# Clustered attention and two mixers: two of twelve probability tiles turned by DMA instead of TensorE

**Trace summary.** One profiled execution on the slowest core, in us unless ns is written; L12 is line 12 of the kernel. 1 busy time (PEld: TensorE's weight loads), 2 busy tenths in 40 slices (PEclk: granted clock), 3 DMA queues, 4 the chain that ended last, 5 costly groups with the idle time before them and its releaser, 6 DMA issues.

```text
span 642.5 us, 10502 instructions
## 1 busy us (share of the span) xinstructions
PE 636.0 (99%) x3866; PEld 565.0 (88%) x3866; DVE 348.6 (54%) x562; ACT 285.4 (44%) x511; POOL 214.2 (33%) x131
## 2 busy tenths in 40 slices
PE   8999999999999999999999999999999999999998
PEld 7767767776776777999999999999989999999997
DVE  6778787787878765632033033123398556651142
ACT  6777777777767763143012013013657145510010
POOL 5574535153448384553030032000464400060000
PEclk8999999999999999999999999999999999999999
DMA  6498665857555422431020010100540220000022
GB/s 224 94 220 191 166 136 132 200 110 190 113 150 116 118 33 67 123 99 66 0 34 17 1 33 17 49 0 1 164 131 1 46 69 1 2 0 1 12 88 98
DMA packets 43343, 53.20 MB, mean 83 GB/s; under 512 B 28368, under 2 KB 32464, under 8 KB 43312
## 3 DMA queue, kind: packets, MB, share of 16 engines
q1 hardware_dynamic: 43312, 52.77, 32.9%
HBM read 24.15 MB, written 3.15 MB: 42 GB/s over the span
## 4 chain that ended last, share of the span: by engine, by line
PE 92%; DVE 4%; ACT 2%; issue 1%; DMA 1%; POOL 0%; POOLq 0%; DVEq 0%
PE ps L573 19%; PE ps L575 19%; PE ps L574 19%; PE ps L630 10%; PE ps L648 10%; PE ps L618 6%; PE ps L619 5%; DVE turn L1441 1%; PE ps L656 1%; PE ps L594 1%; DMA stage<-tok_r_dram 1%; PE ps L609 1%; DVE neg_max L1263 0%; ACT tok_r_s L931 0%; PE ps L745 0%
## 5 line engine op out<-in xcount | busy, mean ns | idle before, releaser
L966 ACT ACTIVATE prob<-ps,neg_max 128x768 f32<-128x768 f32 x96 | 86.4, 900 | 35.0 <-DVE neg_max L1263 34.9
L1263 DVE TENSOR_REDUCE neg_max<-ps 128x1 f32<-128x768 f32 x96 | 90.5, 950 | 13.0 <-PE ps L619 12.3
L1085 ACT ACTIVATE g_s<-ps 128x384 fp32r<-128x384 f32 x48 | 23.6, 492 | 139.4 <-PE ps L575 139.4
L575 PE MATMUL ps<-u_s,ch_s 128*128 128x384 f32 (+1 forms) x256 | 85.5, 334 | 0.0
L573 PE MATMUL ps<-u_s,ch_s 128*128 128x384 f32 (+1 forms) x256 | 85.5, 334 | 0.0
L574 PE MATMUL ps<-u_s,ch_s 128*128 128x384 f32 (+1 forms) x256 | 85.5, 334 | 0.0
L630 PE MATMUL ps<-ident,prob 128*128 128x128 f32 x576 | 84.0, 275 | 0.2 <-DVE pt L1273 0.2
L630 PEld LDWEIGHTS ps<-ident,prob 128*128 128x128 f32 x576 | 67.9, 141 | 15.8 <-ACT prob L966 6.0
L618 PE MATMUL ps<-ka,qa 128*128 128x384 f32 x192 | 73.7, 384 | 0.3 <-ACT prob L966 0.2
L649 PE MATMUL ps<-pt,v_s 128*64 128x384 f32 x192 | 68.8, 494 | 0.0
L648 PE MATMUL ps<-pt,v_s 128*64 128x384 f32 x192 | 68.7, 494 | 0.0
(11 more groups left out here) (164 smaller groups left out, 1335.3 us busy)
## 6 DMA issues: line engine op xcount, KB each, us to landing
stage<-ch_dram SPq DMA_DIRECT2D x9, 768.0 KB, 5.1
qa<-pair_s SPq DMA_DIRECT2D x30, 192.0 KB, 3.0
ka<-pair_s SPq DMA_DIRECT2D x30, 192.0 KB, 4.0
raw<-q_dram SPq DMA_DIRECT2D x8, 384.0 KB, 3.3
raw<-k_dram SPq DMA_DIRECT2D x8, 384.0 KB, 4.7
v_s<-v_dram SPq DMA_DIRECT2D x16, 192.0 KB, 2.4
out_dram<-act_u SPq DMA_DIRECT2D x16, 192.0 KB, 1.9
qb<-pair_s SPq DMA_DIRECT2D x15, 192.0 KB, 3.4
```

The lines of the kernel that those rows point to most:

```text
L575: return pe.matmul(o, a_hi, b_hi, start=False, stop=stop)
L966: act.activation(prob[:, s % 2, :].rearrange("p (c k) -> p c k", c=2), ps[:, 2 * (s % 2):2 * (s % 2) + 2, 0:HS], ACT.Exp, bias=neg_max[:, ...
L1263: dve.tensor_reduce(neg_max[:, s % 12:s % 12 + 1], ps[:, slot:slot + 2, 0:HS], AX.XY, ALU.max, negate=True).then_inc(s_max, 1)
```

**Old kernel.**

| what | value |
|---|---|
| time, median of 3 | 644.7 us (643.99 to 645.86) |
| profiled execution | 644.24 us, span 642.5 us |
| TensorE busy | 636.0 us, 99% |
| TensorE busy in the stretches 50 to 250 us | all of it, granted clock 1.00 |
| VectorE, ScalarE, GpSimd busy, 100 to 150 us | 40.6, 36.5, 22.6 us |
| DMA share, 100 to 150 us | 0.62 |
| one middle pair, by TensorE's products with the centroids | 130.98 to 158.97 us |
| GpSimd's start of two pairs | 131.88 and 159.32 us |
| issue of the one-hot rows in between | 148.44 and 149.04 us |

**Computes.**

```python
# q, k, v: 2 x 8 x 768 x 64; centroids: 8 x 16 x 64
mask = q_assign[:, :, :, None] == k_assign[:, :, None, :]   # argmax cluster of each row
scores = np.where(mask, scale * (q @ k.T), -1e9)
attn = exp(scores - max); attn /= attn.sum() + 1e-9
x = (attn @ v)                                  # B, S, 512
# then a token/channel MLP mixer on x, and a second mixer with cos/sin phases
u = x + h.T;  x2 = u + relu(u @ w_ch1) @ w_ch2
y = w_tok_r @ (x2 * cos(x2 @ w_theta)) + w_tok_i @ (x2 * sin(x2 @ w_theta))
out = (x2 + y) + relu((x2 + y) @ w_ch)
```

**Patch.** Tiles 3 and 9 of pairs 1 to 6 (`turned`) no longer pass through TensorE. ScalarE writes them to `prob_x`, GpSimd copies them into 16-bit halves, the SP queue transposes these by DMA, and GpSimd joins the halves into `pt`. The SP queue's order changes: the q and k loads and the one-hot rows of the first head are issued before tile 9's transposition, and `turn_x` comes after that, a pair later than before and only for pairs 2 and up. The splitting of some weights moves from pair 0 to pair 1 and from the last pairs to after them, and a few of TensorE's, ScalarE's and VectorE's steps change places.

```diff
+TURNED = (3, 9)
+def turned(p, s):
+    return s % 12 in TURNED and not in_first(p, s) and not in_last(p)
...
+            def turn_tile(p, s):
+                n = turned_tiles(p, s)
+                sp.wait_ge(s_p_halves, n + 1)
+                if n:
+                    sp.wait_ge(s_pt_x, n)
+                sp.dma_start_transpose(p_halves_t, p_halves).then_inc(s_p_halves_t, 16)
...
+                if not first:
+                    turn_tile(p, 3)
                 sp.wait_ge(s_score, 12 * p + 6)
                 stack(p + 1, 0)
-                if 0 < p <= DT + 1:
-                    turn_x(p - 1)
-                sp.wait_ge(s_pv, 4 * p + 2)
-                load_v(p + 1, 0)
-                oh_in(p + 1, 0)
                 if not last:
                     sp.wait_ge(s_sims, p + 3)
                     load_qk(p + 2)
+                oh_in(p + 1, 0)
+                if not first:
+                    turn_tile(p, 9)
+                sp.wait_ge(s_pv, 4 * p + 2)
+                load_v(p + 1, 0)
+                if 1 < p <= DT + 1:
+                    turn_x(p - 2)
+                if p == NP - 2:
+                    turn_x(DT)
                 sp.wait_ge(s_score, 12 * p + 12)
                 stack(p + 1, 1)
                 oh_in(p + 1, 1)
...
+            def split_tile(p, s):
+                n = turned_tiles(p, s)
+                pool.wait_ge(s_exp, 12 * p + s + 1)
+                if n:
+                    pool.wait_ge(s_p_halves_t, 16 * n)
+                pool.tensor_copy(p_halves.rearrange("p (h n) -> p h n", h=2),
+                                 prob_x.bitcast(U16).rearrange("p (n h) -> p h n", h=2)).then_inc(s_p_halves, 1)
...
+            def join_tile(p, s):
+                half, t = s // HT % 2, s % HT
+                pool.wait_ge(s_p_halves_t, 16 * (turned_tiles(p, s) + 1))
+                pool.wait_ge(s_pv, 4 * p + s // HT - 1)
+                pool.tensor_copy(pt[:, half, :, t * P:(t + 1) * P].bitcast(U16).rearrange("p k (q h) -> p h k q", h=2),
+                                 p_halves_t.rearrange("p (h k) q -> p h k q", h=2)).then_inc(s_pt_x, 1)
...
+                for i in range(2):
+                    pool.tensor_tensor(pair_s[:, i, 1, :], raw[:, i, :], pair_s[:, i, 0, :],
+                                       ALU.subtract).then_inc(s_qk_split, 1)
+                    if i == 0 and not first:
+                        split_tile(p, 3)
+                if 2 < p <= DT + 2:
+                    join_x(p - 3)
+                if not first:
+                    join_tile(p, 3)
+                if 1 < p <= DT + 1:
+                    split_x(p - 2)
...
+                for n in weights:
+                    weights_hi(n)
+                if not first:
+                    split_tile(p, 9)
+                for n in weights:
+                    weights_lo(pool, n)
+                if scaled and not weights:
                     scale_q(p + 2)
                     centroids_of(p + 2)
+                if not first:
+                    join_tile(p, 9)
...
@@ weighted_v @@
+                if turned(p, after - 3):
+                    pe.wait_ge(s_pt_x, turned_tiles(p, after))
...
@@ TensorE, pair @@
-                transposed(p, 0, 3)
-                transposed(p, 1, 3)
+                if first or last:
+                    transposed(p, 0, 3)
+                    transposed(p, 1, 3)
```

More of the change, by code:

```diff
@@ L44, with in_first, in_last, pe_tiles @@
 HALF_PI = 1.5707963267948966
+TURNED = (3, 9)
+ON_PE = tuple(s for s in range(12) if s not in TURNED)
+def in_first(p, s):
+    return isinstance(p, int) and p == 0 and s < 12
+def in_last(p):
+    return isinstance(p, int) and p == NP - 1
+def turned(p, s):
+    return s % 12 in TURNED and not in_first(p, s) and not in_last(p)
+def pe_tiles(p, s):
+    if in_first(p, s):
+        return s
+    if in_last(p):
+        return len(ON_PE) * p + len(TURNED) + s
+    return len(ON_PE) * (p + s // 12) + len(TURNED) + sum(x < s % 12 for x in ON_PE)
+def turned_tiles(p, s):
+    return len(TURNED) * (p + s // 12 - 1) + sum(x < s % 12 for x in TURNED)
+def prob_slot(p, s):
+    return s % 2 if in_first(p, s) or in_last(p) else ON_PE.index(s % 12) % 2
 def clustered_mixer(nc, q, k, v, cent, tok1, tok2, ch1, ch2, theta_w, tok_r, tok_i, ch, out):
@@ L175, in clustered_mixer @@
         s_pt = [sem("s_pt0"), sem("s_pt1")]
+        s_p_halves = sem("s_p_halves")
+        s_p_halves_t = sem("s_p_halves_t")
+        s_pt_x = sem("s_pt_x")
         s_pv = sem("s_pv")
@@ L273, in weights_lo @@
             eng.tensor_tensor(lo, stage_ap(n), hi, ALU.subtract).then_inc(w_split[n], 1)
+        spare = x2_tok.reshape([P, NT * DM])
+        prob_x = spare[:, 0:S]
+        p_halves = spare[:, S:2 * S].bitcast(U16)
+        p_halves_t = spare[:, 2 * S:3 * S].bitcast(U16).rearrange("p (b q) -> p b q", q=P)
         slots = [x2_tok.reshape([P, NT * DM])[:, i * S:(i + 1) * S].bitcast(U16) for i in range(4)]
@@ L333, in turn_x @@
                     sp.wait_ge(s_x_rows, p)
+                if p == DT + 1:
+                    sp.wait_ge(s_pt_x, 2 * (NP - 2))
                 if p == NP - 1:
@@ L357, in _ @@
             pair(0, first=True)
+            for p in range(1, NP - 2):
+                pair(p)
             load_weights(W_CH1[0])
             load_weights(W_CH1[1])
-            for p in range(1, NP - 2):
-                pair(p)
             pair(NP - 2, last=True)
@@ L365, in _ @@
             load_weights(W_CH1[2])
-            turn_x(5)
-            turn_x(6)
             load_weights(W_CH1[3])
-            turn_x(7)
+            for p in range(DT + 1, NP):
+                turn_x(p)
             def token_major(n):
@@ L442, in split_first, with weights_hi @@
                                        ALU.subtract).then_inc(s_qk_split, 1)
[L444 to L454, removed]
+            def split_tile(p, s):
[5 more added lines that the diff above has]
+                                 prob_x.bitcast(U16).rearrange("p (n h) -> p h n", h=2)).then_inc(s_p_halves, 1)
+            def weights_hi(n):
+                hi, _, _, t, w = chunks[n]
+                pool.wait_ge(s_stage[n % 2], 16 * (n // 2 + 1))
+                rounded(hi, stage_ap(n), [P, t, w]).then_inc(w_split[n], 1)
+            def join_tile(p, s):
[4 more added lines that the diff above has]
+                                 p_halves_t.rearrange("p (h k) q -> p h k q", h=2)).then_inc(s_pt_x, 1)
             def split_x(p):
@@ L475, in join_x, with pair @@
                                  x_turned(p).rearrange("p (h s t) c -> p h s (t c)", h=2, s=2)).then_inc(s_x_rows, 1)
[L477 to L486, removed]
-                    split_x(DT)
-                for n in weights[0:1]:
-                    split_weights(n)
-                if scaled:
+            def pair(p, first=False, scaled=True, weights=()):
+                if not first:
+                    pool.wait_ge(s_stack[0], 96 * p)
+                pool.wait_ge(s_stack[1], 96 * p + 96)
+                rounded(pair_s[:, 1, 0, :], raw[:, 1, :], [P, S]).then_inc(s_qk_split, 1)
+                pool.wait_ge(s_qk_c, p + 1)
+                rounded(pair_s[:, 0, 0, :], raw[:, 0, :], [P, S]).then_inc(s_qk_split, 1)
+                pool.wait_ge(s_qk_split, 4 * p + 6)
+                for i in range(2):
[9 more added lines that the diff above has]
+                    split_x(p - 2)
+                if p == NP - 2:
+                    split_x(DT)
+                for n in weights:
[5 more added lines that the diff above has]
+                if scaled and not weights:
                     scale_q(p + 2)
                     centroids_of(p + 2)
-                for n in weights[1:2]:
-                    split_weights(n)
+                if not first:
+                    join_tile(p, 9)
+                if scaled and weights:
+                    scale_q(p + 2)
+                    centroids_of(p + 2)
             pool.wait_ge(s_k0_lo, 1)
@@ L500, in _, with early @@
             centroids_of(1, first=True)
-            pair(0, first=True, weights=W_TOK2)
-            for p in range(1, NP - 2):
+            pair(0, first=True, weights=W_TOK1)
+            pair(1, weights=W_TOK2)
+            for p in range(2, NP - 2):
                 pair(p)
[L504 to L510, removed]
+            pair(NP - 2, scaled=False, weights=W_CH1[0:1])
+            def early(t):
                 x_tile = x_tok[:, 0:4 * NT, :].rearrange("p (h t) c -> p h t c", h=4)[:, :, t, :]
@@ L515, in _ @@
                 pool.tensor_tensor(lo, x_tile, hi, ALU.subtract).then_inc(s_x_early, 1)
+            pool.wait_ge(s_stack[0], 96 * NP - 96)
+            pool.wait_ge(s_stack[1], 96 * NP)
+            pool.wait_ge(s_sim_pe, NP - 1)
+            pool.wait_ge(s_x, NP)
+            split_weights(W_CH1[1])
+            for t in range(EARLY):
+                early(t)
             split_x(DT + 1)
@@ L519, in _ @@
             split_x(DT + 3)
-            split_weights(W_CH1[3])
```

(83 more changed lines are left out.)

**Forecast.** A loop through GpSimd, tile 3's DMA transposition and the SP queue was to outlast TensorE's 28.0 us a pair: 0.7 once and 3.3 four times, 14 us, less about 1 and some 3, giving 655 us, range 642 to 664.

**Outcome.** The edit cost 2.0% of the run time.

The changed kernel takes 657.65 us (656.7 to 658.24) against 644.35 us (643.71 to 645.86) for the kernel before, measured beside it. The ratio is 1.0199, with a 95% interval of 1.0183 to 1.0215. The profiled execution has a span of 655.5 us, against 642.5.

A forecast was written before the change was run, and what follows sets the result against it.

The forecast's parts named there:

- the side: Whole kernel: slower, at 655 us; chances 0.68 for slower, 0.12 for within 0.3%, 0.2 for faster.
- the loop: Attention pairs: GpSimd's start, tile 3's turning, its product, one-hot rows, SP queue, second stacking, next start; 28.7 or 31.3 us.
- TensorE's pace, and 7.9 us less work: Attention: TensorE sets the pace at 28.0 us a middle pair; twelve tiles of 0.66 us leave it, alone giving 637 us.
- The size of the loop: Attention: 13.2 + 3.6 + 1.2 + 2.6 + 0.35 + 7.7 = 28.7 us a pair, 31.3 with a residual turn.
- Tile 3's way: GpSimd and DMA in a pair: rounding, subtraction, copy into halves, DMA transposition and joining copy take 13.2 us.
- Pairs 1 and 6: Attention's pairs without and after the residual turns: 0.7 us over once; pair 6 gains about 1 us after its last wait.
- The 3 us taken off: Attention's summed loss: some 3 us subtracted because waits that coincide are counted in full.
- The way to faster: SP queue: drains faster than its issue times say, both turned tiles arrive in time, whole 7.9 us gained, 637 us; chance 0.2.

**Why the prediction was right about the side and the loop, and what it had wrong.**

The main cause: tile 3's turning closes a loop, and in the changed kernel one turn of it takes 29.6 to 31.6 us, where TensorE needed 28.0 us for a pair. The loop runs from GpSimd's start on q and k of the next pair through tile 3's copy, transposition and join to the product with v that reads tile 3, from there to the issue of the one-hot rows, and through the SP queue to the second stacking (the second head's six DMAs out of `pair_s`), whose landing releases GpSimd's next start. In the queue tile 9's transposition and that of the residual rows (`turn_x`) stand ahead of this stacking. Putting the residual rows' transposition behind the stacking, with both tiles still turned, brought the kernel from 657.65 to 643.71 us, 13.9 us less and 0.15% under the kernel before. With tile 9 left on TensorE instead it took 644.67 us, and with tile 3 left there, which opens the loop, 646.95. So the loss belongs to the length of the loop and not to one entry of the queue alone.

**TensorE's pace, and 7.9 us less work.** It was argued that twelve tiles of 0.66 us leave TensorE, and that this alone would give 637 us. The transposes do leave: with the new order of work but no tile turned by DMA the kernel took 648.69 us, and with tile 3 turned 644.67, which gives back its whole share of 4.0 us. But the prediction gave the new order no cost, and the 648.69 us are 3.8 us more than the kernel before. That term was missing.

**The loop.** The predicted path is what the trace shows, link by link. The product waited 2.2 to 2.6 us for the join in pairs 3 to 6. Turning only tile 3 left the kernel at 644.67 us and turning only tile 9 gave 646.95, while both together gave 657.65: it takes tile 3 to close the loop and the fuller queue to lengthen it. An attempt to shorten it at GpSimd, with tile 3 copied before GpSimd waits for the stacking, took 662.51 us: the first stacking and with it the one-hot rows came later in the queue, and TensorE waited 12.3 us for these rows.

**The size of the loop.** 31.3 us were predicted for a pair with the residual rows' transposition, and 29.6 to 31.6 were measured. The agreement is partly luck. Tile 3's way was taken as 13.2 us and is 11.95, since its transposition lands in 3.7 to 3.8 us from its issue in these pairs, not 5.1. A transposition holds the queue 1.5 us, not 2.6. Against this, loading v takes 0.9 us and not 0.35, the second stacking takes 8.4 us from its first issue to GpSimd's start and not 7.7, and one term was not in the sum at all.

**The missing term, TensorE's clock.** After three of the four waits the granted clock fell to 0.50, and the product took 1.4 to 1.7 us longer. In two of the pairs this lies in the loop, as the one-hot rows follow the product, and in pair 6 it delays TensorE alone: about 5 us of the 13 in all. With the residual rows' transposition behind the stacking the loop is 27.4 to 27.7 us, no wait for the join is longer than 0.2 us, and this cost vanishes. So a loop that is 1.5 us shorter by the moved issue and 0.5 by a stacking that lands sooner gave back 2.0 to 2.2 us in two pairs and 3.7 to 4.0 in the two in which the clock had fallen, 11.9 together, and 1.4 more behind pair 6's product. The two profiled executions are 14.7 us apart, and 1.2 us of that already stand at pair 2's product, ahead of the first moved issue, where the edit can't be the cause.

**Pairs 1 and 6.** Pair 1 was put at 0.7 us over, as a turn of the loop. From its product to that of pair 2 it took 28.4 us, 0.4 over, but no product waited for a join there; TensorE waited once, 1.18 us, for the one-hot rows. With the residual rows' transposition moved, which leaves the code up to there the same, it took 27.7 us without that wait. Pair 6 was to gain about 1 us after its last wait; it lost 1.6 (11.4 us behind at its product, 13.0 at the end), 1.4 of it by the half clock. The gain isn't there at full clock either: from this product to the last one with v it took 40.36 us with the transposition moved and 40.26 in the kernel before.

**The 3 us taken off.** The sum stood at 13 us of loss, and 3 were taken off for waits that coincide, with no row behind them. The loss measured was 13.3 us. That the sum without this came so near is luck too: it left out 3.8 us for the new order and 5 us for the clock, and its loop was too long where the clock stays up.

**The way to faster.** The named way, a queue that drains in time so that the whole 7.9 us comes through, came only in part and only when the transposition was moved. Even then the kernel was 0.15% faster, at 643.71 and not 637 us. The 3.8 us of the new order are in it. By an estimate from the middle pairs, 28.46 us in the new order less 1.32 us for two tiles, TensorE would need 27.1 us for a pair, and these pairs take 27.4 to 27.7, with the product starting right behind the join: the loop is about level with TensorE's work and not clear of it. What the rest of the distance to 637 us consists of is open.

**What to carry to other kernels.**

When work is moved from a full engine to a queue, follow the queue once around: what stands behind the new entries, what waits for that, and whether it leads back to the moved work. If it does, add up the loop and compare it with the period of the busy engine; an entry that nobody needs soon goes behind the one that closes the loop. A small overshoot costs more than itself when the waiting engine's clock falls after the wait.

**What the runs showed of the hardware that was not expected.**

- A DMA transposition of the same 128 x 1536 16-bit tile held the SP queue 2.5 to 2.7 us and landed 5.0 to 5.1 us after its issue (6.4 us once) in the attention of the kernel before, where each was issued right behind six stacking DMAs. It held the queue 1.3 to 1.7 us and landed after 3.7 to 4.5 us in the attention of the changed kernel. With the residual rows' transposition behind the second stacking it stands behind six such DMAs and two of one-hot rows, and held the queue 1.3 to 1.5 us. Nothing here isolates why.
- Waits of 2.19, 2.23 and 2.27 us were followed by a product at half clock, one of 2.61 us was not. The length of the wait alone doesn't decide.
- With the residual rows' transposition ahead of it the second stacking took 8.4 to 8.5 us from first issue to GpSimd's start, and with that transposition moved behind it 7.9. The Trainium skill, "DMA: Bandwidth & Descriptors", Issuing engines are not separate DMA queues, says that all DMAs end up interleaved on the same 16 engines, whoever issues them. By that a transposition issued elsewhere would still cost the stacking its half microsecond; no run here tried it.
